# First-layer maps as fp32 column tiles with a gathering product, and a Sinkhorn that starts later

**Profiler page.** How to read it: one execution, slowest core, us unless ns; L and a number is a source line. 1 busy time by engine, 2 the same in 40 slices (tenths; PEclk the granted TensorE clock), 3 DMA queues, 4 the chain that set the end, 5 groups by cost and what they waited for, 6 DMA issues and landing times.

```text
span 1148.6 us, 14955 instructions
## 1 busy us (share of the span) xinstructions
PE 1086.2 (95%) x6235; PEld 854.7 (74%) x6235; DVE 495.7 (43%) x866; ACT 353.2 (31%) x740; POOL 219.6 (19%) x175
## 2 busy tenths in 40 slices
PE   6777878979999999999999999999999999999998
PEld 4556553457888888888888888888888888888887
DVE  4667653366334433433353335333533353335331
ACT  4536541242223222322232323232422132214210
POOL 4666511150112011201120112020202021102000
PEclk7789787979999999999999999999999999999999
DMA  8889836922010101100220022001100120000111
GB/s 240 228 253 259 248 121 274 423 76 74 1 74 3 71 1 74 41 33 1 74 74 1 1 74 74 1 1 74 74 1 10 64 74 1 1 1 28 46 39 53
DMA packets 16498, 93.49 MB, mean 81 GB/s; under 512 B 2352, under 2 KB 2736, under 8 KB 12336
## 3 DMA queue, kind: packets, MB, share of 16 engines
q1 hardware_dynamic: 15424, 77.86, 20.0%
q10 hardware_dynamic: 1008, 14.68, 3.6%
HBM read 87.82 MB, written 4.72 MB: 81 GB/s over the span
## 4 chain that ended last, share of the span: by engine, by line
PE 83%; DVE 2%; ACT 1%; issue 0%; DVEq 0%
PE banks L1290 23%; PE banks L1292 23%; PE banks L1291 23%; PE banks L1266 6%; PE banks L1195 1%; PE banks L1256 1%; PE banks L1257 1%; PE banks L1173 1%; PE banks L1185 1%; PE banks L1229 0%; PE banks L1062 0%; PE banks L1126 0%; DVE h_lo L982 0%; DVE hid_sum L889 0%; PE banks L1161 0%
## 5 line engine op out<-in xcount | busy, mean ns | idle before, releaser
L1290 PE MATMUL banks<-w_hi,h_hi 128*128 128x512 f32 x1152 | 455.3, 395 | 1.4 <-DVE acc L972 1.4
L1292 PE MATMUL banks<-w_hi,h_lo 128*128 128x512 f32 x1152 | 452.0, 392 | 0.0
L1291 PE MATMUL banks<-w_lo,h_hi 128*128 128x512 f32 x1152 | 449.4, 390 | 0.0
L956 DVE SCALAR_TENSOR_TENSOR h_lo<-banks,h_hi 128x512 fp32r<-128x512 f32 (+1 forms) x320 | 203.8, 638 | 486.8 <-ACT h_hi L691 486.8
L691 ACT ACTIVATE h_hi<-banks 128x512 fp32r<-128x512 f32 (+1 forms) x320 | 177.7, 555 | 590.4 <-PE banks L1266 590.4
L1292 PEld LDWEIGHTS banks<-w_hi,h_lo 128*128 128x128 f32 x1152 | 216.3, 188 | 51.8
L1290 PEld LDWEIGHTS banks<-w_hi,h_hi 128*128 128x128 f32 x1152 | 216.7, 188 | 48.2 <-DVE acc L972 1.9
L1291 PEld LDWEIGHTS banks<-w_lo,h_hi 128*128 128x128 f32 x1152 | 216.7, 188 | 47.7
L514 POOL TENSOR_TENSOR w_lo<-ring,w_hi 128x2048 fp32r<-128x2048 f32 x15 | 69.1, 4609 | 446.5 <-ACT w_hi L666 446.5
L1266 PE MATMUL banks<-cT,tst 128*128 128x512 f32 (+1 forms) x320 | 120.1, 377 | 1.3 <-DVE h_lo L956 1.2
L521 POOL TENSOR_TENSOR w_lo<-ring,w_hi 128x512 fp32r<-128x512 f32 x36 | 54.6, 1541 | 258.4 <-ACT w_hi L682 258.0
(11 more groups left out here) (144 smaller groups left out, 657.7 us busy)
## 6 DMA issues: line engine op xcount, KB each, us to landing
ring<-in_wts SPq DMA_DIRECT2D x25, 2048.0 KB, 7.7
ring<-in_wts ACTq DMA_DIRECT2D x7, 2048.0 KB, 12.5
vwin<-in_vwin SPq DMA_DIRECT2D x16, 384.0 KB, 7.5
qk<-in_q SPq DMA_DIRECT2D x16, 288.0 KB, 5.6
qk<-in_k SPq DMA_DIRECT2D x32, 144.0 KB, 6.3
vraw<-in_vpool SPq DMA_DIRECT2D x16, 288.0 KB
out<-acc SPq DMA_DIRECT2D x18, 256.0 KB, 2.0
mask<-in_mask SPq DMA_DIRECT2D x1, 96.0 KB, 3.0
```

Of the source, the lines that this page charges most:

```text
L956: e.scalar_tensor_tensor(out=h_lo[:, g % 2, f, 0:w], in0=z_bank(g, f)[:, 0:w], scalar=0.0, in1=h_hi[:, g % 2, f, 0:w], op0=ALU.max, op1=AL ...
L1290: e.matmul(b[:, :], h_hi[:, g % 2, f, tile], w2_hi[:, f, :], start=(f == 0), stop=False)
L1291: e.matmul(b[:, :], h_hi[:, g % 2, f, tile], w2_lo[:, f, :], start=False, stop=False)
L1292: got = e.matmul(b[:, :], h_lo[:, g % 2, f, tile], w2_hi[:, f, :], start=False, stop=(f == FT - 1))
```

**Starting point.**

- time, median of 3: 1147.75 us (1146.29 to 1148.92)
- profiled execution, its own time / its span: 1150.4 us / 1148.6 us
- TensorE matmul busy: 1086.2 us, 95%
- VectorE / ScalarE / GpSimd busy: 495.7 / 353.2 / 219.6 us
- result products L1290, L1291, L1292: 1152 of each
- split of `w1`, high parts (L666, ScalarE): x15, 1907 ns each
- split of `w1`, low parts (L514, GpSimd): x15, 4609 ns each
- low part of a hidden block (L956, VectorE): x320, 638 ns each

**Task.**

```python
def _moe_ref(x, phi, w1, w2):            # E = 8 experts of 4 slots, F = 1024
    ...
    for e in range(E):
        h = np.maximum(slot_input[e] @ w1[e], 0.0)
        slot_out[e] = h @ w2[e]
    slot_out = slot_out.reshape(n_slots, D)
    ...
    return (c @ slot_out).astype(np.float32)      # c: 2304 x 32

def _moe2_ref(x, w_gate, w1, w2):        # 8 experts, F = 1024
    logits = x @ w_gate
    logits = logits - logits.max()
    P = np.exp(logits)
    for _ in range(8):
        P /= P.sum(1, keepdims=True) + 1e-09
        P /= P.sum(0, keepdims=True) + 1e-09
        P *= N / E
    out = np.zeros((N, D), dtype=np.float32)
    for e in range(E):
        h = np.maximum(x @ w1[e], 0.0)
        ye = h @ w2[e]
        out += P[:, e:e + 1] * ye
    return out.astype(np.float32)
```

**Patch.** The map's first product uses the slot outputs in plain fp32 (`s_t`, 32 columns per block of 128 inputs) against unsplit `w1`: four products, each into its own 32-column tile of the array and so its own 32 rows of the PSUM bank. ScalarE and VectorE take that result in a high and a low part, and two products with a 0/1 matrix (`gather`) sum the four row blocks and lay the sum out three times as `tst` wants it. All splits of `w1` go. In the steady part the map and its gathering product are one tile apart. At the start expert 0's maps go ahead of the gate; the Sinkhorn starts after the first hidden blocks and runs its eight iterations in the first four tiles, whose results are copied out unweighted and weighted four tiles later. VectorE takes half of the `w2` splits of expert 0 too.

```diff
+UNSCALED = 4
...
             if g <= 1:
                 for f in (2, 6):
-                    step.setdefault(f, []).append(("sinkhorn", 3 + 4 * g + 2 * t + (f == 6)))
-            if more and (ci, t) in ((3, 0), (3, 2)):
-                step.setdefault(3, []).append(("map", e_ + 1, t // 2))
-                if t == 0:
-                    step[3].append(("w1", e_ + 1, 1))
+                    step.setdefault(f, []).append(("sinkhorn", 4 * g + 2 * t + (f == 6)))
+            if more and ci == 3:
+                step.setdefault(3, []).append((("map", "gather")[t % 2], e_ + 1, t // 2))
...
     def scalar(e):
...
         on.wait_ge(sT_pe, "turned")
+        e.activation(s_t[:, :, :], bank[0][:, :].rearrange("p (k s) -> p k s", k=KT)[:, :, 0:SLOTS],
+                     ACT.Copy).then_inc(s_t_copied.sem, 1)
         e.activation(sT[:, :, :], bank[0][:, :].rearrange("p (k s) -> p k s", k=KT), ACT.Copy).then_inc(sT_hi.sem, 1)
...
-        split_w1(0, 0)
+        map_part(0, 0)
+        map_part(0, 1)
         on.wait_ge(gw_pe, "gate")
         e.activation(gw[:, :], bank[1][:, 0:E], ACT.Copy).then_inc(gw_hi.sem, 1)
-        on.wait_ge(k_dve, "bias")
-        e.activation(mat, bank[4][:, 0:TT * E].rearrange("p (t e) -> p t e", e=E), ACT.Exp,
-                     bias=one[:, 2:3]).then_inc(k_exp.sem, 1)
-        split_w1(0, 1)
+        split_w2(0, 0)
+        split_w2(0, 1)
         map_split(0, 0)
         map_split(0, 1)
         for f in range(FT):
             hidden(0, f)
-            split_w2(0, f)
+            if f + 2 < FT:
+                split_w2(0, f + 2)
+            if f == 3:
+                on.wait_ge(k_dve, "bias")
+                e.activation(mat, bank[4][:, 0:TT * E].rearrange("p (t e) -> p t e", e=E), ACT.Exp,
+                             bias=one[:, 2:3]).then_inc(k_exp.sem, 1)
...
     def vector(e):
...
+        def map_part(e_, c):
+            on.wait_ge(map_part_hi, (e_, c))
+            if e_:
+                on.wait_ge(map_gathered, (e_ - 1, c))
+            e.tensor_tensor(t_lo[:, c, :], map_bank(e_, c)[:, :], map_cols(e_, c),
+                            ALU.subtract).then_inc(map_part_lo.sem, 1)
...
+            if e_ == 0 and T < UNSCALED:
+                e.tensor_copy(acc[:, T, :], b[:, :]).then_inc(added.sem, 1)
+                return
...
+        def scale_result(T):
+            on.wait_ge(added, tiles_of[T])
+            e.tensor_scalar(acc[:, T, :], acc[:, T, :], prob[:, T, 0:1], None, ALU.mult).then_inc(scaled.sem, 1)
+
+        map_part(0, 0)
+        map_part(0, 1)
+        on.wait_ge(gw_hi, "hi")
+        e.tensor_tensor(gw[lo_rows, :], bank[1][lo_rows, 0:E], gw[lo_rows, :], ALU.subtract).then_inc(gw_lo.sem, 1)
+        split_w2(0, 0)
         map_split(0, 0)
-        sinkhorn(0)
         map_split(0, 1)
+        on.wait_ge(gw_pe, "logits")
+        e.tensor_reduce(one[:, 0:1], bank[4][:, 0:TT * E], AX.X, ALU.max).then_inc(k_dve.sem, 1)
         for f in range(FT):
             hidden(0, f)
-            split_w2(0, f)
-            if f % 3 == 2:
-                sinkhorn(1 + f // 3)
+            if f + 2 < FT:
+                split_w2(0, f + 2)
...
+        on.wait_ge(k_exp, "exp")
+        on.wait_ge(filled, "eps_row")
+        sinkhorn_rows(0)
...
-            if n == 2:
-                for gt in tiles_of[:2]:
-                    add_result(*gt)
-            if n >= 2:
-                add_result(g, t)
+            add_result(g, t)
+            if UNSCALED <= n < 2 * UNSCALED:
+                scale_result(n - UNSCALED)
...
     def tensor(e):
...
         def hidden_map(e_, c):
...
             for kt in range(KT):
-                e.matmul(map_bank(e_, c)[:, :], sT[:, kt, :], hi_[:, kt, :], start=(kt == 0), stop=False)
-                got = e.matmul(map_bank(e_, c)[:, :], sT[:, kt, :], lo_[:, kt, :], start=False, stop=(kt == KT - 1))
+                got = e.matmul(map_bank(e_, c)[SLOTS * kt:SLOTS * (kt + 1), :], s_t[:, kt, :],
+                               w1_of(unit1(e_))[:, kt, BANK * c:BANK * (c + 1)], start=True, stop=True,
+                               tile_position=(0, SLOTS * kt))
             got.then_inc(map_done.sem, 1)
+
+        def map_gather(e_, c):
+            on.wait_ge(filled, "gather_none")
+            on.wait_ge(map_part_lo, (e_, c))
+            e.matmul(map_bank(e_, c)[:, :], gather[:, :], map_cols(e_, c), start=True, stop=False)
+            e.matmul(map_bank(e_, c)[:, :], gather[:, :], t_lo[:, c, :], start=False, stop=True).then_inc(
+                map_gathered.sem, 1)
...
         hidden_map(0, 0)
-        sinkhorn(0)
         hidden_map(0, 1)
+        on.wait_ge(sT_lo, "lo")
...
+        map_gather(0, 0)
+        map_gather(0, 1)
+        on.wait_ge(gw_lo, "lo")
+        for t in range(TT):
+            got = e.matmul(bank[4][:, E * t:E * (t + 1)], cT[:, P * t:P * (t + 1)], gw[:, :], start=True, stop=True)
+        got.then_inc(gw_pe.sem, 1)
         for f in range(FT):
             hidden(0, f)
```

More of the change, by code:

```diff
@@ L207, in program @@
     hid_sum = sb(mid, "hid_sum", [P, 2, FT, SLOTS_E])
-    gw = sb(mid, "gw", [P, E], F32R)
     ring3 = sb(mid, "ring3", [P, 3, UNIT])
@@ L218, in program @@
     w2_lo = sb(dense, "w2_lo", [P, FT, D], F32R)
-    w1_hi = sb(dense, "w1_hi", [P, KT, BANK], F32R)
-    w1_lo = sb(dense, "w1_lo", [P, KT, BANK], F32R)
     tst = sb(dense, "tst", [P, 2, FF], F32R)
+    t_lo = sb(dense, "t_lo", [P, 2, BANK], F32R)
+    gather = sb(dense, "gather", [P, P], F32R)
+    s_t = sb(dense, "s_t", [P, KT, SLOTS])
+    gw = sb(dense, "gw", [P, E], F32R)
+    small = sb(dense, "small", [P, TT + 3 * E + 8])
     dense.close()
-    sink = ExitStack()
-    small = sb(sink, "small", [P, TT + 3 * E + 8])
-    sink.close()
     slots = [ring[:, n, :] for ring, count in ((ring2, 2), (ring5, 5), (ring3, 3)) for n in range(count)]
@@ L300, in program @@
     down_done = mark("hidden_down", range(E))
-    filled = mark("filled", ["share", "eps", "eps_row"])
+    filled = mark("filled", ["share", "eps", "eps_row", "gather", "gather_none"])
     c_dve = mark("combine", ["max", "less", "sum", "eps", "rec"])
@@ L309, in program @@
     s_copied = mark("slots_copied", ["copied"])
+    s_t_copied = mark("slots_turned_copied", ["copied"])
     sT_pe = mark("slots_turned", ["turned"])
@@ L320, in program @@
         for kind in ("row_sum", "row_rec", "rows", "col_sum", "col_rec", "cols")])
-    w1_hi_done = mark("w1_hi", experts)
-    w1_lo_first = mark("w1_lo_dve", [(0, 1)])
-    w1_lo_done = mark("w1_lo", [ec for ec in experts if ec != (0, 1)])
     map_done = mark("map", experts)
+    map_part_hi = mark("map_part_hi", experts)
+    map_part_lo = mark("map_part_lo", experts)
+    map_gathered = mark("map_gathered", experts)
     map_hi = mark("map_hi", experts)
@@ L329, in program @@
     w2_hi_done = mark("w2_hi", w2_steps)
-    w2_lo_dve = mark("w2_lo_dve", [(e_, f) for e_, f in w2_steps if e_ and f % 2 == 0])
-    w2_lo_pool = mark("w2_lo", [(e_, f) for e_, f in w2_steps if not e_ or f % 2])
+    w2_lo_dve = mark("w2_lo_dve", [(e_, f) for e_, f in w2_steps if f % 2 == 0])
+    w2_lo_pool = mark("w2_lo", [(e_, f) for e_, f in w2_steps if f % 2])
     z_done = mark("z", steps_f)
@@ L337, in program @@
     added = mark("added", tiles_of)
+    scaled = mark("scaled", range(UNSCALED))
     def unit1(e_):
@@ L360, in shared_bank, with w2_lo_mark, map_cols @@
         return bank[SHARED[turn_of[job] % len(SHARED)]]
[L362 to L371, removed]
+    def w2_lo_mark(f):
+        return w2_lo_pool if f % 2 else w2_lo_dve
+    def map_cols(e_, c):
+        return tst[:, e_ % 2, BANK * c:BANK * (c + 1)]
     def map_bank(e_, c):
@@ L433, in sync @@
                 elif not second:
-                    for c in range(2):
-                        on.wait_ge(w1_hi_done, (e_, c))
-                        on.wait_ge(w1_lo_mark(e_, c), (e_, c))
+                    on.wait_ge(map_done, (e_, 1))
                 else:
                     for f in (FT - 2, FT - 1):
-                        on.wait_ge(w2_lo_mark(e_, f), (e_, f))
+                        on.wait_ge(w2_lo_mark(f), (e_, f))
             e.dma_start(slots[UNIT_SLOT[u]], wts_d[u, :, :]).then_inc(unit_in[UNIT_SLOT[u]].sem, 16)
@@ L507, in gpsimd @@
                 ALU.mult).then_inc(c_scaled.sem, 1)
[L509 to L515, removed]
         def split_w2(e_, f):
-            if e_ and f % 2 == 0:
+            if f % 2 == 0:
                 return
@@ L522, in split_w2 @@
                             ALU.subtract).then_inc(w2_lo_pool.sem, 1)
-        on.wait_ge(sT_lo, "lo")
-        split_w1(0, 0)
         for f in range(FT):
@@ L530, in gpsimd @@
                 for kind, *of in plan[g, t, f]:
-                    if kind == "w1":
-                        split_w1(*of)
-                    elif kind == "w2":
+                    if kind == "w2":
                         split_w2(*of)
-            if g // NCH + 1 < E and (g % NCH, t) == (2, 0):
-                split_w1(g // NCH + 1, 0)
```

(79 more changed lines are left out.)

**Estimate beforehand.** TensorE was taken to set the pace from 276 us to the end, so each product removed there counts in full. Maps 10.5 us plus handover 7 us gave 17.5 us, from 1147.75 to 1130 us, range 1124 to 1138 us.

**Effect.** Change in run time: -1.2%.

The changed kernel takes 1134.51 us (median of 4 runs, 1126.53 to 1137.01) against 1147.02 us; the ratio is 0.9877, with a 95% interval of 0.9837 to 0.9916. In the next comparison it took 1132.15 us against 1146.95 us, 0.9883 (0.9848 to 0.9918). It is faster, by 12.5 and by 14.8 us, a little over 1%.

What follows compares the result with a forecast made beforehand.

Steps and rivals of the forecast that it cites:

- 10.5 us for the maps: Steady part: seven maps at 1.8 to 2.5 us instead of 3.66 us, saving 8 to 13 us, say 10.5.
- 7 us for the handover: Slots to first result product: about 8 us sooner, the 1.44 us wait gone, 2.5 us taken back; net 7 us.
- the forecast price of a group: Steady maps: four fp32 column-tile products cost 0.45 to 0.8 us, from 0.48 us for four in the slot-softmax stage.
- The reasons given: Handover: maps need no split weights and run while the gate waits; hidden products follow the logits at once, about 8 us sooner.
- the 1.44 us: Handover: TensorE's wait for the weighting, 1.44 us before the change, was to go.
- the old 0.225 us each: Handover: the 18 logit products, at 0.225 us each before the change; logits to end near 238 us afterwards.
- The cost taken back for VectorE: Sinkhorn stretch: VectorE, busy 4.48 of 5 us, gets all eight iterations and four copies; 2.5 us taken back.
- The way to the slower side: Column tiles don't overlap, about 0.6 us each; a map takes 5.7 us, ending at 1155 us; slower had chance 0.04.

**Why the prediction was right in its time and wrong in its parts.**

**The main cause of the gain is the handover between the slot stage and the dense tiles.** By the traces it gives 10.9 us, from the turning of the slots to expert 1's first map (92.36 us before, 81.50 after; 80.00 to 81.52 in four traces with the new handover), and the seven steady maps give 3.3 us (827.44 us from that map to the end before, 824.13 after). The forecast had it the other way round: 10.5 us for the maps, 7 us for the handover. Its 1130 us lay within 5 us of the measured 1134.5 and 1132.2 us by luck, because one error partly made up for the other: 7.2 us too much for the maps, 3.9 us too little for the handover, so 17.5 us forecast against 14.2 us by the traces and 12.5 and 14.8 us by the times.

**The maps, wrong: a group of four column-tile products was priced at 0.45 to 0.8 us and costs 1.19 us.** The step that failed was reading a row of the slot stage, `x16` in 1.90 us, as sixteen products, so 0.48 us for four. The slot stage's program issues eight products there (two halves of four column tiles): each fp32 product stands in the trace as two records. Four of them take 0.86 us even among their own kind: in expert 0's two groups, which follow each other, the weight loads for four records start 0.43 us apart (227.85 and 228.28 us), and four products are eight records. The rest of the 1.19 us, 0.33 us, comes with a lone group between full-width products. I take it for the change of mode, between the array as a whole and the array in 32-column tiles, which the forecast had allowed for; no run has a lone group without that change. A map after is thus 2 x 1.19 + 4 x 0.235 = 3.3 us against 3.7 us before, and an expert 0.46 us shorter, seven times. With the old sixteen products put back for experts 1 to 7 alone, an expert took 111.61 us again and the end came 3.2 us later after expert 1's map. With bf16 operands in the same column tiles the group was four records and added 0.55 us, an expert took 109.91 us, and the kernel 1124.9 us: the forecast price of a group, and the size of the forecast gain, belong to one-pass products.

The Trainium skill says in FP8 and Floating Point Precision, "TensorE Precision Notes", that true fp32 takes four passes through the array; the traces agree as far as they go, with 0.86 us for four fp32 products of 512 columns side by side against 0.23 us from one full-width product to the next, 3.7 times. It says in TensorEngine Tiling (Array Packing), "Key Properties", that changing the tiling mode drains the engine; the traces fit that without isolating it, with 0.33 us around a lone fp32 group, and 0.32 us around the bf16 one if the 0.23 us of one full-width product are taken off its 0.55 us.

**The handover, right in kind and too small: the first result product came 11.7 us sooner, not 8.** The reasons given were right: expert 0's maps no longer wait for split weights and run while the gate is worked on, and the hidden products follow the logits. Two things were undervalued. First, the Sinkhorn iterations among the hidden products held TensorE: before, it waited 2.7 us there for column sums and then 1.4 us for the weighting, and after for neither. With the gate's chain (maximum and exponential) and three iterations put back into the changed kernel and the results weighted at once, TensorE waited 6.0 us for column sums, the first result product came 18.9 instead of 12.6 us after the slots, expert 1's first map 6.2 us later, and the kernel took 1138.8 us instead of 1132.2. So I estimate the move of the Sinkhorn at 4 to 6 of the 10.9 us. The forecast named the move but counted only the 1.44 us and its cost on VectorE later. Second, the logits were carried over at the old 0.225 us each, a row read at half clock; they took 2.07 us in all instead of 4.00 us, as the filled gap kept the granted clock at its full level until after them (in a second execution it fell among them, and they took 2.80 us). Alone the clock is worth little: the kernel before with throwaway products in its two idle gaps had the fast logits too, then waited for GpSimd's split of the first weights, and reached the first result product 1.8 us and expert 1's map 1.1 us sooner, while that last distance scatters by 1.5 us among traces of the same handover. The remaining 5 to 7 us hold the clock and the maps' new place and form; no run separates these.

**The cost taken back for VectorE didn't show.** The forecast took back 2.5 us for eight iterations and four copies on VectorE, against the 1.44 us of the wait that goes. From the first result product to expert 1's first map TensorE waited for nothing in either trace of the changed kernel, so VectorE kept up. The stretch is no shorter for all that, 68.1 us before and 68.9 and 68.1 us after. The cost fell on TensorE itself: with what they delay the product behind them, the column-sum products take it 2.5 and 2.1 us for eight iterations, against 1.1 us for five before. And more of the stretch ran at half clock: nine result products at 0.43 us each in the first trace and seven in the second, against six before.

**The way to the slower side didn't come.** Column tiles that don't overlap would have cost 5.7 us a map. They do overlap: four fp32 records start every 0.43 us, though each of them is shown with a duration of 0.59 us.

**What to carry to other kernels.**

Before dividing a row's time by its count, compare the count with what the program issues: a product can stand in the trace more than once, and then its price is the sum of its records. fp32 column tiles save little against split one-pass products when TensorE sets the pace (3.3 against 3.7 us a map here), but they do away with the splits, which matters where a product waits for them. At the seam between two stages, move small chains that go back and forth between engines (here the Sinkhorn) to where TensorE has other work in its queue: that gave more than the products removed.

**What the runs showed of the hardware that was not expected.**

An fp32 product of the changed kernel's maps is recorded as two matmuls, a bf16 product as one: four products of 32 columns by 512 gave `x8` in 1.06 us and `x4` in 0.41 us. A bf16 view of fp32 words with every second element skipped streamed without a visible price: its group added 0.55 us, which is one common step of 0.23 us and 0.32 us more, about what the fp32 group shows beyond its records too (0.33 us); no run has the same operand dense beside it. The granted clock fell to its half level at the seam even in the changed kernel, 0.50 between 235 and 240 us after TensorE had been busy 8.62 of 10 us, and so the first nine result products still ran at 0.43 us each. How long it stays down differs between executions, and with it the distance from the slots to expert 1's first map: 81.50 us with a clock of 0.84, 0.50 and 0.64 in the three 5 us stretches from 230 to 245 us, 80.00 us with 1.00, 0.59 and 0.72.
